# A two-stage attention kernel: where ScalarE copies a head's low part within a step

### What is the reference?

```python
scores = scale * q @ k.T                      # 576 x 576, causal
scores = where(causal, -1e9, scores + minimum(bias, 0))   # bias in the first attention only
attn = exp(scores - max); attn /= sum(attn) + 1e-9
out = attn @ v
```

### Which lines change?

In every step 2, ACT issues the step's exponential first and the copy of the low part behind it. `act_step` serves both attention stages. The instructions, their sizes, their waits and what they signal stay the same; the end of each stage (`act_flush`) is not touched.

```diff
@@ -1318,9 +1318,9 @@
         def act_step(act, ph, c, d, u, h, i):
             g = 2 * u + h
             act_pt(act, ph, d, NT * g + i)
+            act_exp(act, ph, c, d, NT * g + i)
             if i == SCALE_STEP and exists(d, g - 2):
                 act_low_part(act, ph, d, g - 2)
-            act_exp(act, ph, c, d, NT * g + i)
 
         def act_flush(act, ph, between=lambda: None):
             d = ph.bodies
```

### Where does the old version spend its time?

How to read it: one execution, slowest core, us unless ns; L and a number is a source line. 1 busy time by engine, 2 the same in 40 slices (tenths; PEclk the granted TensorE clock), 3 DMA queues, 4 the chain that set the end, 5 groups by cost and what they waited for, 6 DMA issues and landing times.

```text
span 953.2 us, 16869 instructions
## 1 busy us (share of the span) xinstructions
PE 892.8 (94%) x5233; PEld 753.8 (79%) x5233; DVE 474.9 (50%) x1241; ACT 448.7 (47%) x1152; POOL 231.9 (24%) x303
## 2 busy tenths in 40 slices
PE   7899999999988899999999999999998999999987
PEld 4777777777776688888888888888998887888966
DVE  4888787888876443231131113111215657565563
ACT  3777777778875332211111112111114667666664
POOL 3444536353442100000000000000002717163421
PEclk9999999999999799999999999999998899999999
DMA  9665655565411132400000000000001111212122
GB/s 203 149 148 139 158 132 150 130 155 130 125 39 45 45 111 89 111 1 1 1 0 1 1 1 1 1 0 1 2 1 25 26 39 39 81 44 70 34 67 67
DMA packets 94673, 61.02 MB, mean 64 GB/s; under 512 B 68246, under 2 KB 76668, under 8 KB 94620
## 3 DMA queue, kind: packets, MB, share of 16 engines
q1 hardware_dynamic: 93420, 60.03, 24.1%
q10 hardware_dynamic: 1200, 0.30, 0.2%
HBM read 41.24 MB, written 4.91 MB: 48 GB/s over the span
## 4 chain that ended last, share of the span: by engine, by line
PE 85%; issue 6%; DVE 4%; ACT 3%; DMA 1%; DVEq 0%; ACTq 0%; SPq 0%
PE slot L917 11%; PE slot L918 11%; PE slot L919 11%; PE ptp L961 8%; PE ptp L917 7%; PE ptp L919 7%; PE ptp L918 7%; PE O L991 7%; PE slot L941 5%; PE slot L942 4%; PE slot L1050 2%; PE ptp L975 1%; PE slot L945 1%; PE slot L1055 1%; PE slot L1087 1%
## 5 line engine op out<-in xcount | busy, mean ns | idle before, releaser
L1440 ACT ACTIVATE hhi<-ptp 128x512 fp32r<-128x512 f32 (+1 forms) x80 | 44.4, 555 | 326.3 <-PE ptp L919 326.3
L1738 DVE SCALAR_TENSOR_TENSOR hlo<-ptp,hhi 128x512 fp32r<-128x512 f32 (+1 forms) x80 | 51.0, 638 | 282.4 <-ACT hhi L1440 282.4
L1285 ACT ACTIVATE Pb<-biased,row_min 64x576 f32<-64x576 f32 (+4 forms) x240 | 144.8, 603 | 83.5 <-DVE row_min L1541 81.8
L961 PE MATMUL ptp<-identf,Pb 128*128 128x128 f32 (+1 forms) x720 | 114.2, 267 | 32.6 <-issue 31.2
L1552 DVE TENSOR_TENSOR PTlo<-ptp,PThi 128x320 fp32r<-128x320 f32 (+4 forms) x240 | 116.2, 485 | 19.9 <-ACT PThi L1298 15.0
L918 PE MATMUL ptp<-ulo,w1hi 128*128 128x512 f32 (+1 forms) x320 | 118.7, 371 | 0.0
L917 PE MATMUL ptp<-uhi,w1hi 128*128 128x512 f32 (+1 forms) x320 | 118.7, 371 | 0.0
L919 PE MATMUL ptp<-uhi,w1lo 128*128 128x512 f32 (+1 forms) x320 | 118.5, 370 | 0.0
L917 PE MATMUL slot<-hhi,w2hi 128*128 128x512 f32 (+1 forms) x320 | 117.9, 368 | 0.3 <-DVE hlo L1738 0.3
L919 PE MATMUL slot<-hhi,w2lo 128*128 128x512 f32 (+1 forms) x320 | 117.7, 368 | 0.0
L918 PE MATMUL slot<-hlo,w2hi 128*128 128x512 f32 (+1 forms) x320 | 117.7, 368 | 0.0
(11 more groups left out here) (181 smaller groups left out, 1782.3 us busy)
## 6 DMA issues: line engine op xcount, KB each, us to landing
KX<-QK SPq DMA_DIRECT2D x48, 288.0 KB, 4.0
ncum<-neg_cum SPq DMA_DIRECT2D x32, 288.0 KB, 3.8
norm<-factors SPq DMA_DIRECT2D x46, 144.0 KB, 3.1
qkn<-in_q SPq DMA_DIRECT2D x32, 128.0 KB, 3.1
vn<-in_v SPq DMA_DIRECT2D x32, 128.0 KB, 3.0
w1raw<-in_moe_w_ch SPq DMA_DIRECT2D x16, 256.0 KB, 2.8
w2raw<-in_moe_w_ch SPq DMA_DIRECT2D x16, 256.0 KB, 3.1
out<-osb SPq DMA_DIRECT2D x16, 256.0 KB, 2.1
```

What stands on the lines that cost most here:

```text
L961: last = pe.transpose(ptp[n % 2][:, j * w:(j + 1) * w], Pb[i][0:w, j * P:(j + 1) * P], identf[0:w, 0:w])
L1285: act.activation(Pb[i][0:w, 0:n], biased[0:w, m % 2, 0:n], ACT.Exp, bias=row_min[0:w, m % 10:m % 10 + 1], scale=-1.0, accum_out=row_sum[u] ...
L1738: dve.scalar_tensor_tensor(out=hlo[f % 2][:, 0:n], in0=hidden_bank(c, f), scalar=0.0, in1=hhi[f % 2][:, 0:n], op0=ALU.max, op1=ALU.subtrac ...
```

### How fast was the old version?

| what | value |
|---|---|
| time, median of 3 (lowest to highest) | 955.03 us (953.16 to 955.24) |
| profiled execution, its own time | 954.96 us |
| profiled execution, span | 953.2 us |
| first attention, 30 to 273 us of the span: PE, DVE, ACT busy | 222.8, 197.5, 191.9 of 243 us |
| feed-forward stage, 273 to 720 us: PE, DVE, ACT busy | 436.0, 125.5, 96.7 of 447 us |
| second attention, 720 to 940 us: PE, DVE, ACT busy | 202.3, 134.5, 142.6 of 220 us |
| copies of a low part by ACT (L1316), both stages | 48 of 0.594 us |
| DVE's additions that follow them (L1570) | 48 of 0.690 us |

### What was predicted before the run?

First attention was taken as bounded by PE's work and, at a few points per head, a chain through DVE to PE. First attention's 9 to 16 us plus second's 2 to 4 gave +11 to +20, likeliest +16: 971 us, range 960 to 977.

### Did it help?

Slower: a run takes 2.3% more time than it did.

| what | before | after |
|---|---|---|
| time, median | 955.13 us (4 runs, 953.16 to 961.52) | 977.74 us (4 runs, 974.15 to 983.79) |
| ratio | | 1.0234, 95% interval 1.0196 to 1.0273 |
| profiled execution, span | 953.2 us | 977.0 us |
| first attention, four heads (127.80 to 160.77; 133.92 to 168.80) | 32.97 us | 34.88 us |

The kernel became 22.6 us slower. The four heads of the last row are measured from one of DVE's additions to the fourth behind it, in the steady part of the first attention.

The account below looks back on a forecast made before the run.

Parts of the forecast that it names:

- That the addition would start about 0.55 us later, and with it the minimum, the low part and PE's transposes by as much: Step 2 of a first-attention head: DVE's addition waits for ACT's later copy, delaying step 3's minimum and what follows by 0.55 us.
- That the earlier exponential is worth nothing: ACT's exponential ends about 0.6 us sooner, but its transposes wait for DVE's low part anyway, so nothing is gained.
- The rival, 951 us by an earlier exponential: If most heads wait for the exponential, about 0.1 us saved in each of 44 heads; chance of faster 0.05.
- First attention, 30 heads at 0.3 to 0.55 us, 9 to 16 us: The copy moves in 30 heads, each losing 0.3 to 0.55 us since PE's slack may return some; 9 to 16 us.
- the sum's likeliest case: Both attention stages together: likeliest +16 us within +11 to +20 us.
- Second attention, half of 14 heads swallow the delay and the others give 2 to 4 us: In about half, PE has projections and DVE's long wait for it swallows the delay; the others add 2 to 4 us.

### Why the prediction came out right in its cause and short in its size

**The main cause of the 22.6 us** is that DVE runs its instructions in order and now stands idle until ACT's later copy has landed, 0.55 us in one head and 0.82 us in the next, 33.4 us in all against 2.8 before. What stands behind the addition is needed at once: the minimum of step 3, for which ACT's exponential waits, and the low part of the probabilities, for which PE's next transposes wait. Two kernels show it from both sides; beside them the kernel before took 955.57 us. With ACT's new order kept and DVE's addition moved behind that minimum, the kernel took 963.48 us; of the 7.9 us left, the move alone costs 4.1 (959.71 us with ACT's old order). With ACT's old order kept and DVE's addition made twice, which holds the minimum up by 0.73 us, it took 980.42 us. The Trainium skill, "PSUM — Partial Sum Buffer", "Engine vs sequencer instructions", says that the queues of ScalarE and VectorE are strictly first in, first out. The trace agrees: DVE left a ready minimum of step 3 alone for those 0.55 us, and took it at once where it stood ahead of the addition.

**That the addition would start about 0.55 us later, and with it the minimum, the low part and PE's transposes by as much** was right in the cause and in part in the path. DVE was idle 0.55 us in one head in two and 0.82 us in the other, where the exponential, now first, waited 0.21 us for the row minimum of step 2, a wait that the copy used to cover. The prediction read one head and took it for both. In the head that it read the minimum came 0.49 us later, but the low part and the transposes only 0.25 us. The full half microsecond shows on another path, which the prediction did not name: ACT's exponential of step 3 waited 0.40 us for the minimum, and ACT's next high part and DVE's low part of it came 0.50 and 0.40 us later. Four heads took 1.91 us more, 0.48 each, inside the 0.3 to 0.55 us that the prediction took for a head.

**That the earlier exponential is worth nothing** was right as far as the runs show. The rival, 951 us by an earlier exponential, found nothing: with the addition moved away, the exponential first still took 963.48 us against 959.71 us with the copy first.

**First attention, 30 heads at 0.3 to 0.55 us, 9 to 16 us.** With the change in that stage alone the kernel took 971.94 us, 16.4 us more than the kernel before, or 0.55 us for each head; by the positions of the additions in the changed kernel the stage lost 15.1 us. The term was right only at its top, and the sum's likeliest case took less. The slack that was to give part back is there, but small: in 200 us DVE's new wait was 15.6 us, and its wait for PE's scores shrank by 4.0 us.

**Second attention, half of 14 heads swallow the delay and the others give 2 to 4 us.** This step failed. The stage grew by 7.2 us from its first addition to its last; a batch in it at a lower clock accounts for up to 2.9 us of that, so at least 4.3 us are waits. By the runs it is about 6 us (977.74 against 971.94 us). At a full clock in both traces a batch of four heads went from 53.7 to 56.2 us, 0.6 us a head, while the stage's first and last stretches grew by only 0.45 and 0.44 us. The prediction took one minimum of step 3, in front of which DVE had waited 2.23 us for PE's scores, as the picture of half of the heads. In that batch it was the picture of one in four. Before, and then in the changed kernel, the minimum with that wait, and another that had a wait of 0.88 us:

```profile
869.90 0.29 DVE L1541 CUSTOM_DVE_ANT_0 biased<-slot,zmask 128x128 f32<-128x128 f32 x1 [0.88 <-PE slot L942]
...
887.41 0.29 DVE L1541 CUSTOM_DVE_ANT_0 biased<-slot,zmask 128x128 f32<-128x128 f32 x1 [2.23 <-PE slot L942]
```

```profile
890.03 0.29 DVE L1541 CUSTOM_DVE_ANT_0 biased<-slot,zmask 128x128 f32<-128x128 f32 x1 [0.88 <-PE slot L942]
...
907.53 0.29 DVE L1541 CUSTOM_DVE_ANT_0 biased<-slot,zmask 128x128 f32<-128x128 f32 x1 [1.46 <-PE slot L942]
```

The wait of 2.23 us gave way to 1.46 and took up the whole delay. The wait of 0.88 us stayed as long as it was, because PE's scores came later too; a wait for an engine that is itself delayed swallows nothing. By how much later each addition comes than before, less its own wait for the copy, the four heads lost 0.5, 1.3, 0.8 and 0.0 us. Why one lost 1.3 us, more than DVE's 0.79 us of idle time in it, was not taken apart.

**The clock, for which the sum had no term.** In the profiled execution of the changed kernel PE was busy 9.6 us longer with the same instructions, and two stretches of it, a batch and the end, account for 5.8 us at a granted clock of 0.94 against 1.00 and of 0.70 against 0.86. The four runs of the changed kernel followed the clock, 974.15 us at a mean of 0.984 and 983.79 us at 0.961. Seven runs of the kernel before at 0.982 or 0.983 took 953.07 to 955.62 us, 954.52 us in the median. So at a like clock the waits cost about 19.6 us, the top of the predicted sum of 11 to 20 us, and about 3 us of the 22.6 came with the lower clock; this is an estimate that rests on the one run at 0.984. That waiting more made the clock fall is not shown; the runs don't separate it from chance.

### What carries over to other kernels?

Putting an instruction behind another on an engine with spare time is not free if a third engine waits for its result in order: look at what stands behind the waiting instruction, not at the busy shares (DVE was busy 197.5 of 243 us here). Such a wait is mended on the waiting side, by putting work that is ready in front of it. And before one head, batch or tile is multiplied up, look at one of each kind: two kinds of head here had idle times of 0.55 and 0.82 us, and in a batch of the second attention one head in four made up for its idle time.

### What did the runs show that was not expected?

Moving DVE's 0.69 us addition one step back, behind the minimum of step 3, cost 4.1 us although it adds nothing. The steady first attention shows where: four heads took 33.58 us against 32.97, which over 30 heads would be 4.6 us, an estimate. In one head of two the minimum does come sooner and nothing is lost. In the other DVE has a bank of PE's to read out in between and then waits 0.47 us for the scores of step 3; the addition, now behind that minimum, comes in front of the low part of step 3. With the copy first and the addition moved:

```profile
138.36 0.29 DVE L1541 CUSTOM_DVE_ANT_0 biased<-slot,ncum 128x128 f32<-128x128 f32 x1 [0.47 <-PE slot L945]
138.58 0.68 DVE L1570 TENSOR_TENSOR summed<-O,low_part 64x512 f32<-64x512 f32 x1
...
140.19 0.41 PE L961 MATMUL ptp<-identf,Pb 128*128 128x128 f32 x2 [0.34 <-issue]
```

Counted from the start of the exponential of step 2, that low part comes 0.51 us later than before and PE's transposes 0.50 us later. So the addition did its harm by its place here too: idle time that DVE could have filled with it stands in front of the minimum, and it runs when the low part is due.

The end of the kernel ran slower although nothing of the change stands in it. Its windows in the changed kernel, the granted clock being the number behind POOL's:

```profile
955.00:960.00 5.00, 2.82 (x16) 1.90 (x15) 3.57 (x12) 2.84 (x8) 1.66 (x2) 0.90 0.11 26
960.00:965.00 5.00, 5.00 (x17) 4.49 (x18) 2.07 (x5) 0.99 (x3) 0.00 (x0) 0.50 0.02 3
965.00:970.00 5.00, 5.00 (x14) 3.87 (x14) 1.17 (x4) 1.19 (x3) 0.00 (x0) 0.58 0.00 0
970.00:975.00 5.00, 3.56 (x16) 2.63 (x14) 0.00 (x0) 2.50 (x5) 0.00 (x0) 1.00 0.57 211
```

PE was busy 2.8 of the 5 us ahead, then worked without a gap at 0.50 of the clock, which is the lower level of 1.2 GHz; the matmuls of the output stood at 0.43 us each in the chain of waits, and at 0.23 us once the clock was back at 2.4 GHz, from 969.5 us on. The kernel before had such a dip in the same place, behind 5 us with 3.1 us of PE work, but was back at full speed within about 5 us, so its last 14.4 us were 17.2 us here.
